# Row maxima turned by one transpose, spread by a masked VectorE multiply; copies of q high and k high both on ScalarE

### Which function is being tuned?

```python
def _attn_ref(q, k, v, g_q, g_k):            # q, k, v: (4, 12, 448, 64)
    q_n, k_n = rmsnorm(q, g_q), rmsnorm(k, g_k)   # x / sqrt(mean(x*x) + 1e-6) * g
    scores = 1 / sqrt(64) * q_n @ k_n.T
    scores = scores - max(scores, axis=-1)
    attn = exp(scores)
    attn = attn / (sum(attn, axis=-1) + 1e-9)
    return attn @ v
x = transposed, reshaped to (1792, 768)
x = relu(x @ w_in) ** 2 @ w_out              # dense layer, 2048 wide
return experts(x)                            # 8 experts, 1024 wide, one for each token, gated
```

### What does the change do?

The maxima of a head (112 x 4) are turned by one transpose to 4 x 112 instead of four to 1 x 448. VectorE multiplies them, repeated along the row, with a mask that is -1 where the partition is the tile and 0 elsewhere, and writes 4 rows of `q_ml` instead of ScalarE's one; the ones in `k_oh` add the 4 rows up in the score. ScalarE takes the copy of k high from VectorE, and VectorE's step has another order.

```diff
+            pool.memset(minus_one_at[:], 0.0).then_inc(mask_set, 1)
+            pool.wait_ge(mask_set, 1)
+            pool.affine_select(out=minus_one_at[:], in_=minus_one_at[:], compare_op=ALU.not_equal, fill=-1.0, base=0,
+                               pattern=[[-1, TB], [0, QP]], channel_multiplier=1).then_inc(mask_set, 1)
...
 # ScalarE
-            def set_shift(u, m):
-                i, r = 6 * u + m, m % 3
-                act.wait_ge(max_turned, i + 1)
-                act.activation(q_ml[r][0:1], turn[0:1], ACT.Copy, scale=-1.0).then_inc(shift_set, 1)
...
+            def copy_k(u, m):
+                i, r = 6 * u + m, m % 3
+                act.wait_ge(k_high, i + 1)
+                act.copy(k_hl[r][0:D], k_oh[r][D:P].bitcast(F32)).then_inc(k_copied, 1)
...
                 if there(u, m):
                     exp_half(u, m, 0)
-                if there(u, m + 1):
-                    set_shift(u, m + 1)
                 if there(u, m):
                     exp_half(u, m, 1)
                 if there(u, m + 3):
                     high_q(u, m + 3)
                     high_k(u, m + 3)
                     high_q_again(u, m + 3)
+                    copy_k(u, m + 3)
                 if there(u, m + 5) and not filling(u, m):
                     square(u, m + 5)
...
 # VectorE
+            def set_shift(u, m):
+                i, r = 6 * u + m, m % 3
+                dve.wait_ge(max_turned, i + 1)
+                dve.tensor_tensor(q_ml[r][0:TB].rearrange("p (t q) -> p t q", t=TB), turn[0:TB, 0:QP].unsqueeze(1).broadcast_to([TB, TB, QP]),
+                                  minus_one_at[:], ALU.mult).then_inc(shift_set, 1)
...
-            def copy_k(u, m):
-                r = m % 3
-                dve.tensor_copy(k_hl[r][0:D], k_oh[r][D:P].bitcast(F32)).then_inc(k_copied, 1)
...
                 if n is not None and 1 <= phase <= TB:
                     invert(n, phase - 1)
+                if there(u, m + 1):
+                    set_shift(u, m + 1)
                 if there(u, m + 2):
                     max_half(u, m + 2, 0)
+                if there(u, m + 5) and not filling(u, m):
+                    sums_of_squares(u, m + 5)
                 if there(u, m + 3):
                     low_q(u, m + 3)
                     low_k(u, m + 3)
                 if there(u, m + 2):
                     max_half(u, m + 2, 1)
-                if there(u, m + 3):
-                    copy_k(u, m + 3)
-                if there(u, m + 5) and not filling(u, m):
-                    sums_of_squares(u, m + 5)
...
 # TensorE
                 if c == 0:
                     pe.wait_ge(q_copied, i + 1)
                     pe.wait_ge(k_copied, i + 1)
+                    pe.wait_ge(k_low, i + 1)
...
-                for t in range(TB):
-                    mm = pe.transpose(turn[0:1, t * QP:(t + 1) * QP], maxima[r][:, t:t + 1], ident[0:QP, 0:QP])
-                mm.then_inc(max_turned, 1)
+                pe.transpose(turn[0:TB, 0:QP], maxima[r][:], ident[0:QP, 0:QP]).then_inc(max_turned, 1)
```

More of the change, by code:

```diff
@@ L68, in attention_moe_kernel @@
         const_set = sem("const_set")
+        mask_set = sem("mask_set")
         ones_set = sem("ones_set")
@@ L157, in attention_moe_kernel @@
         rrms = [asb(f"rrms{r}", [QP, 2, TB]) for r in range(2)]
+        minus_one_at = asb("minus_one_at", [TB, TB, QP])
         q_hh = [asb(f"q_hh{r}", [P, S], F32R) for r in range(3)]
@@ L556, in exp_half @@
                 act.activation(prob[r][:, 2 * c:2 * c + 2], score[:, 2 * c:2 * c + 2], ACT.Exp).then_inc(exped, 1)
-            def set_shift(u, m):
-                i, r = 6 * u + m, m % 3
-                act.wait_ge(max_turned, i + 1)
-                if isinstance(u, int) and m == 0:
-                    act.wait_ge(const_set, 6)
-                act.activation(q_ml[r][0:1], turn[0:1], ACT.Copy, scale=-1.0).then_inc(shift_set, 1)
             def high_q(u, m):
@@ L771, in sums_of_squares @@
                 dve.tensor_scalar(msq[r][:], ssq[r][:], 1.0 / D, EPS_RMS, ALU.mult, ALU.add).then_inc(mean_sq, 1)
+            def set_shift(u, m):
+                i, r = 6 * u + m, m % 3
+                dve.wait_ge(max_turned, i + 1)
+                if isinstance(u, int) and m == 0:
+                    dve.wait_ge(const_set, 6)
+                    dve.wait_ge(mask_set, 2)
+                dve.tensor_tensor(q_ml[r][0:TB].rearrange("p (t q) -> p t q", t=TB), turn[0:TB, 0:QP].unsqueeze(1).broadcast_to([TB, TB, QP]),
+                                  minus_one_at[:], ALU.mult).then_inc(shift_set, 1)
             def max_half(u, m, c):
```

### What does the profiler show before the change?

How to read it: one execution, slowest core, us unless ns; L and a number is a source line. 1 busy time by engine, 2 the same in 40 slices (tenths; PEclk the granted TensorE clock), 3 DMA queues, 4 the chain that set the end, 5 groups by cost and what they waited for, 6 DMA issues and landing times.

```text
span 1218.9 us, 19540 instructions
## 1 busy us (share of the span) xinstructions
PE 1170.1 (96%) x6502; PEld 1027.6 (84%) x6502; DVE 653.2 (54%) x978; ACT 651.5 (53%) x1047; POOL 524.0 (43%) x380
## 2 busy tenths in 40 slices
PE   5999999999999999999999999994999999999997
PEld 3666666666799999999999999994999999999997
DVE  6778888887355446454645442324443444334443
ACT  4888888888544435544444433332544455444544
POOL 5444554454245424453444412231455444454443
PEclk9999999999999999999999999995999999999999
DMA  2253222212333323324233423333566656676654
GB/s 69 72 187 111 56 56 56 56 51 81 111 107 105 110 98 105 104 85 168 77 103 103 160 93 104 104 124 98 192 224 232 214 175 214 207 232 232 216 195 168
DMA packets 181885, 160.22 MB, mean 131 GB/s; under 512 B 31600, under 2 KB 156016, under 8 KB 181840
## 3 DMA queue, kind: packets, MB, share of 16 engines
q1 hardware_dynamic: 178960, 148.01, 38.0%
q0 software_dynamic: 2880, 11.63, 2.5%
HBM read 141.65 MB, written 19.72 MB: 132 GB/s over the span
## 4 chain that ended last, share of the span: by engine, by line
PE 88%; POOL 4%; issue 2%; DVE 2%; ACT 2%; DMA 1%; SPq 0%; POOLq 0%; ACTq 0%; DVEq 0%
PE banks L1092 12%; PE banks L1129 10%; PE banks L1131 10%; PE banks L1130 10%; PE banks L1188 6%; PE banks L1195 6%; PE banks L1192 6%; PE banks L1261 4%; PE banks L1263 4%; PE banks L1262 4%; PE banks L1052 3%; PE banks L1077 3%; PE banks L1078 3%; POOL wout_lo L484 2%; PE banks L1064 2%
## 5 line engine op out<-in xcount | busy, mean ns | idle before, releaser
L484 POOL TENSOR_TENSOR wout_lo<-w_raw,wout_hi 128x768 fp32r<-128x768 f32 x145 | 268.2, 1854 | 445.4 <-ACT wout_hi L643 441.8
L643 ACT CAST wout_hi<-w_raw 128x768 fp32r<-128x768 f32 x146 | 121.7, 834 | 120.6 <-PE banks L1263 77.6
L826 DVE TENSOR_TENSOR win_lo<-w_raw,win_hi 128x768 fp32r<-128x768 f32 x147 | 151.9, 1034 | 30.7 <-ACT win_hi L637 23.6
L1092 PE MATMUL banks<-prob,v_ones 112*128 112x448 f32 x384 | 167.6, 541 | 0.7 <-ACT even_raw L589 0.7
L1188 PE MATMUL banks<-g_hi,wout_lo 128*128 128x448 f32 x384 | 144.0, 375 | 0.3 <-DVE g_lo L835 0.3
L833 DVE TENSOR_TENSOR g_raw<-g_raw 128x448 f32<-128x448 f32 x64 | 54.0, 844 | 166.8 <-ACT g_raw L654 166.7
L1129 PE MATMUL banks<-xhi,win_lo 128*128 128x448 f32 (+1 forms) x384 | 141.1, 367 | 1.1 <-DVE logits L878 1.1
L1195 PE MATMUL banks<-g_hi,wout_hi 128*128 128x448 f32 x384 | 141.9, 369 | 0.0
L1192 PE MATMUL banks<-g_lo,wout_hi 128*128 128x448 f32 x384 | 141.9, 369 | 0.0
L1130 PE MATMUL banks<-xlo,win_hi 128*128 128x448 f32 (+1 forms) x384 | 140.4, 366 | 0.0
L1131 PE MATMUL banks<-xhi,win_hi 128*128 128x448 f32 (+1 forms) x384 | 140.4, 366 | 0.0
(11 more groups left out here) (146 smaller groups left out, 2365.1 us busy)
## 6 DMA issues: line engine op xcount, KB each, us to landing
w_raw<-in_moe_w_dram SPq DMA_DIRECT2D x168, 384.0 KB, 3.7
w_raw<-in_moe_w_in_dram SPq DMA_DIRECT2D x64, 384.0 KB, 3.9
w_raw<-in_moe_w_out_dram SPq DMA_DIRECT2D x64, 384.0 KB, 4.5
xrow<-sorted_rows SPq DMA_DIRECT2D x11, 772.0 KB, 6.4
sorted_rows<-empty_row SPq DMA_DIRECT2D x8, 772.0 KB, 4.2
qk_raw<-in_q_dram SPq DMA_DIRECT2D x48, 112.0 KB, 2.4
qk_raw<-in_k_dram SPq DMA_DIRECT2D x48, 112.0 KB, 2.2
v_ones<-in_v_dram SPq DMA_DIRECT2D x48, 112.0 KB, 2.5
```

Of the source, the lines that this page charges most:

```text
L484: pool.tensor_tensor(wout_lo[c % 2][:], w_raw[c % RAW][:, 1], wout_hi[c % 2][:].bitcast(F32), ALU.subtract).then_inc(w_out_low, 1)
L826: dve.tensor_tensor(win_lo[c % 2][:], w_raw[c % RAW][:, 0], win_hi[c % 2][:].bitcast(F32), ALU.subtract).then_inc(w_in_low, 1)
L1092: mm = pe.matmul(weigh, v_ones[r][:, t], prob[m % 3][:, t], start=(t == 0), stop=(t == TB - 1))
```

### How fast was the old version?

| what | value |
|---|---|
| time, median of 3 (lowest, highest) | 1221.91 us (1221.6, 1223.14) |
| the profiled execution: time, span | 1220.9 us, 1218.9 us |
| busy: PE, DVE, ACT, POOL | 1170.1, 653.2, 651.5, 524.0 us |
| 150 to 250 us: PE, DVE, ACT, POOL busy; granted clock | 100.00, 83.25, 84.05, 51.41 us; 1.00 |
| 0 to 30 us (filling): PE busy; granted clock | 30.00 us, PEld 14.78; 1.00 |
| L581 ACT, second copy of q high (64x448), mean | 562 ns |
| L563 ACT, shift out of `turn` (1x448), mean | 529 ns |
| L791 DVE, k low (64x448), mean | 627 ns |
| L795 DVE, copy of k high (64x448), mean | 457 ns |
| L771 DVE, mean square from its sum, mean | 172 ns |
| L801 DVE, a quarter of the reciprocals of a pair of heads, mean | 847 ns |

### Did it help?

The kernel now needs 10.3% more time.

| | before | after |
|---|---|---|
| time, median (lowest, highest) | 1222.05 us (1221.6, 1223.14) | 1349.76 us (1339.95, 1351.62) |
| ratio to before, 95% interval | 1 | 1.1027 [1.0974, 1.1081] |
| the profiled execution: time, span | 1220.9, 1218.9 us | 1350.0, 1347.9 us |

A forecast was written before the change was run, and what follows sets the result against it. TensorE bounded the attention before; a loop through ScalarE, VectorE and TensorE would bound it after. From 1222.05 us, 43 x 2.07 = 89 us more, other steps saving 1 or 2, nothing for clock: 1309 us, range 1288 to 1328.

The forecast's parts named there:

- the loop: Attention steps 0 to 42, through ScalarE, VectorE and TensorE: 8.3 us a step, 2.07 over 6.23, 89 us more.
- The gain of one transpose for four: TensorE's attention step: 0.29 us less of 0.39, 14 us over 48 steps were TensorE still the bound.
- ScalarE's part from the start of q high to the start of the square: ScalarE in the loop: 1.68 us before, about 2.27 with the copy of k high at some 0.59 more.
- q low to the maxima: VectorE in the loop, after the sums and ahead of the maxima's own 1.09 us: 1.36 us.
- the way from the end of the maxima to the next q high: Back to TensorE with weight load 0.35 us, held-up shift about 0.1, then the head's transposes ending at 1.64.
- The sums and their scaling: VectorE in the loop, after ScalarE's square: sum of squares (0.69) and scaling, about 0.8 us, to 5.42.
- The forecast's sum: One loop step from the transpose of maxima: square ends at 4.58, sums at 5.42, maxima at 7.87, then 8.3 us.
- The term for the clock: TensorE's clock in the loop's gaps of 2 us: may fall, but nothing added, as filling had all of it.

### Why was the prediction wrong: the loop was foreseen, the clock it cost was not?

**The main cause.** Of the 128 us that the changed kernel loses, a loop through three engines makes about 94, and the clock that TensorE loses in the loop's gaps about 33. VectorE's new order sums the squares of head m+5 before q low, k low and the second maxima, while ScalarE squares that head last in its step. TensorE's next transpose waits for those maxima, so each step closes this loop: 8.42 us at full clock, where TensorE's own work before was 6.23. The order alone, put into the kernel before, made it 1334.86 us against 1222.58; with only the order put back, the changed kernel took 1210.6. With the square moved ahead on ScalarE, and VectorE's new order kept, it took 1207.73. The pair of orders is the cause, neither alone.

**The gain of one transpose for four: right, but hidden.** Forecast 0.29 us in a step, 14 us in all, if TensorE stayed the bound. With the loop opened the undisturbed step is 5.94 us where it was 6.23, and the time is 12.0 us (order put back) or 14.9 us (square moved ahead) below the kernel before.

**The loop: right in kind, its size a little low.** Forecast 8.3 us for a step; the chain shows 8.42. ScalarE's part from the start of q high to the start of the square is 2.26 us (forecast 2.27), q low to the maxima 1.36 (1.36), the way from the end of the maxima to the next q high 2.11 (2.09). The sums and their scaling take 0.93 us until q low starts, where I had 0.8. Over 43 steps the 0.12 us make 5 us. The forecast's sum had a slip that hid a little of this: it starts q high at 1.68 us where the head's transposes end at 1.64, and goes from 4.58 to 5.42 with sums of 0.8. Its terms as stated add up to 8.24 us.

The wait holds up q low, whose input had been ready for 3.2 us (234.16 to 237.38), since VectorE stands at the sums. The Trainium skill, "TensorE: Matmul & The Clock Gate", the table at its head, gives ScalarE, VectorE and GpSimd a strict first-in, first-out queue; the trace agrees, with 2.97 us of VectorE idle ahead of the sums and nothing drawn forward.

**The step that failed: "The gaps of 2 us may cost clock, but filling, with gaps too, had all of it, so I add nothing."** The filling is the first 30 us, in which the pipeline fills. The term for the clock was put at nothing, and it measured 33 us. In the changed kernel the granted clock was 0.90 in 150 to 250 us and 0.86 in 250 to 350, and it read 0.50 from 241 to 243.5 us, just after TensorE had been idle for 2.19 us. That is the level of 1.2 GHz, and TensorE's parts of the loop (a half of the rough scores, one block of the weighing, a head's transposes) then take 3.29 us instead of 1.77. At 1.52 us for each such step, 33 us would be about 22 of the 43 steps; in the trace 26 of them last over 9.0 us, several slowed only in part. Two added matmuls per step in the gap, 1.5 us of useless work, brought the clock to 1.00 in 60 to 290 us and the time from 1349.76 to 1316.8 us. The runs of the unaltered changed kernel point the same way: the one with the highest mean clock, 0.955, took 1339.95 us, the three at 0.948 to 0.950 took 1349.53 to 1351.62.

The evidence for that sentence was misread. I took the clock of the filling from the profile's column of the granted clock, 1.00 for the first 30 us (from and to, length, busy us of PE, PEld, DVE, ACT and POOL, then clock, DMA share, GB/s):

```profile
0.00:30.00 30.00, 14.78 (x54) 9.93 (x55) 19.17 (x32) 15.10 (x24) 17.35 (x26) 1.00 0.28 71
```

(The table of the kernel before has this row wrong too: 30.00 us is the length of the stretch, TensorE was busy for 14.78 of it, and 9.93 are its weight loads.) The matmuls of the same stretch say otherwise. TensorE's timeline of the kernel before, within the filling:

```profile
23.69 0.57 PE L1077 MATMUL banks<-q_ml,k_oh 128*112 128x448 f32 x1
24.06 0.57 PE L1078 MATMUL banks<-q_hh,k_hl 128*112 128x448 f32 x1
...
28.19 0.37 PE L1078 MATMUL banks<-q_hh,k_hl 128*112 128x448 f32 x1
28.39 0.36 PE L1077 MATMUL banks<-q_ml,k_oh 128*112 128x448 f32 x1
```

Their starts lie 0.37 us apart at 24 us and 0.20 at 28 us, for the same work. A head's four transposes took 0.76 us at 13.77 us, as in the changed kernel's stretch that reads 0.50, and 0.38 once the pipeline ran. So TensorE ran at about half clock in the filling until 24 us, and the column had not shown it. Read so, the filling gave no ground for adding nothing. Whether its gaps or only the start of the kernel kept the clock low there, this trace does not separate.

The Trainium skill, the same page, section "What's actually happening", has the throttled state as the default, released by activity. By that rule the trace agrees: slow matmuls in the filling, and a clock that came back when the gap was filled.

With 94 us for the loop and 33 us for the clock the sum is 1222 + 94 + 33 = 1349 us. Against the forecast of 1309 us, the loop's size makes 5 of the missing 41 us and the clock 33. Both parts rest on runs; what was not tried is a kernel that holds the loop and a full clock without added work, so the 33 us include whatever else the two matmuls moved.

### What carries over to other kernels?

When an operation moves up in one engine's order, look up where its producer stands in the other engine's order: if the producer is last in its step and the consumer now holds up what starts the next step, the step's length becomes the sum of the chain through all engines, whatever their busy shares. Price the idle time that this makes on TensorE at its lower clock too, and check a clock reading against the spacing of equal matmuls in the same stretch. Such a loop is opened from either end: here the consumer put back gave 1210.6 us, and the producer moved ahead into ScalarE's idle time 1207.73 us.

### What did the runs show of the hardware that was not expected?

- The granted clock read 1.00 in every stretch of the first 30 us of the kernel before, while equal matmuls started 0.37 us apart until 24 us and 0.20 us apart from 27.6 us on.
- With gaps of at most 2.2 us in each step of the loop, most of them near 2, the clock went to its lower level again and again (0.83 to 1.00 in stretches of 20 us, between 60 and 420 us), and with 0.6 to 0.7 us of gap left it read 1.00 from 60 to 290 us, and 0.91 in one later stretch of 20 us.
- Useless work made a kernel faster: 1.5 us more of matmuls in a step, 33 us less in the time.
